# Fewer attention transfers, the work at the seam of two layers in another order, in a fused attention and expert kernel

### What does this kernel compute?

```python
# q, k, v: (4, 8, 576, 64); x has N = 2304 rows of 512; all float32
rel = pos[:, None] - pos[None, :]                    # attention over a window of 64
scores = where((rel >= 0) & (rel < 64), q @ k.T / 8, -1e9)
x = softmax(scores) @ v                              # heads joined: 2304 x 512
h = x @ w_in                                         # 512 x 2048
x = (h * (1 / (1 + exp(-1.702 * h)))) @ w_out        # 2048 x 512
noisy = x @ w_gate + log1p(exp(x @ w_noise)) * noise # 8 experts
top2 = the two largest of noisy; weights = softmax over the two
out[rows of e] += weight * (relu(x[rows of e] @ w1[e]) @ w2[e])   # 512 x 1024, 1024 x 512
```

### What was edited?

- An attention step asks for k in two transfers (before: four) and for v in three (before: four). q comes for two steps at once, in two transfers (before: two for each step). ScalarE asks for the first k and v.
- In the beginning six weight blocks are split instead of eight, from the first step on. The gate's weights are asked for at the end of the first group, and TensorE waits for them ahead of the first routing product instead of ahead of the dense layer.
- In the dense layer the transposes and products of the attention sit at two places per pair of chunks instead of more.
- At the seam SyncE asks for the rows of the experts (before: ScalarE), the routing of the last two groups sits earlier, and the turned rows have two buffers.

```diff
-BEGUN = 8
+BEGUN = 6
...
-    q_v = q.rearrange("b (c two) (g t p) d -> b c two g p t d", two=2, g=GROUPS, p=TP)
+    q_v = q.rearrange("b h (g t p) d -> b g t p h d", g=GROUPS, p=TP)
...
-        q_raw = [row(f"q_raw{i}", [TP, 2, P]) for i in range(2)]
+        q_raw = [row(f"q_raw{i}", [TP, 2, 2 * P]) for i in range(2)]
...
-        xr = row("xr", [P, DM])
+        xr = [row(f"xr{i}", [P, DM]) for i in range(2)]
...
+        def load_x(eng, idx):
+
+            after(eng, xe_turned, idx - 1)
+            after(eng, meta_taken, idx - 1)
+            row = eng.value_load(row_of[0:1, idx:idx + 1], min_val=0, max_val=E * CAP - P)
+            load_rows(eng, row, idx % 2, x_loaded[idx % 2])
...
+        def load_q(eng, duo):
+
+            b, g, c = step_of(2 * duo)
+            after(eng, qk_turned, 2 * duo - 2)
+            for t in range(2):
+                eng.dma_start(q_raw[duo % 2][:, t].rearrange("p (h d) -> p h d", h=4), q_v[b, g, t][:, 2 * c:2 * c + 4]).then_inc(q_loaded[duo % 2], 16)
+
+        def load_k(eng, n):
+            b, g, c = step_of(n)
+            par, start = n % 2, g * AG
+            after(eng, qk_turned, n - 1)
+            for t in range(2):
+                first_row = start - QB + t * P
+                skipped = QB if first_row < 0 else 0
+                eng.dma_start(by_head(k_raw[par])[skipped:P, t], k_v[b, c, :, first_row + skipped:first_row + P].rearrange("h p d -> p h d")).then_inc(k_loaded[par], 16)
+
+        def load_v(eng, n):
+            b, g, c = step_of(n)
+            par, start = n % 2, g * AG
+            after(eng, attended, n - 1)
+            for w in range(GB):
+                first_row = start + (w - 1) * QB
+                skipped = QB if first_row < 0 else 0
+                eng.dma_start(v_win[par][skipped:P, w], v_v[b, c, :, first_row + skipped:first_row + P].rearrange("h p d -> p h d")).then_inc(v_loaded[par], 16)
...
-            load_qk(0)
-            load_qk(1)
-            load_v(0)
+            load_q(sp, 0)
+            load_q(sp, 1)
             load_w(0)
             load_w(1)
-            load_qk(2)
-            load_v(1)
+            load_k(sp, 2)
+            load_v(sp, 1)
             load_w(2)
             load_w(3)
             for i in range(PER_GROUP + LEAD):
                 if i < PER_GROUP + 1:
-                    load_qk(i + 3)
+                    if i % 2 == 0:
+                        load_q(sp, i // 2 + 2)
+                    load_k(sp, i + 3)
                 if i >= 3:
-                    load_v(i - 1)
-                if i >= 2:
+                    load_v(sp, i - 1)
+                if 2 <= i < BEGUN + 2:
                     load_w(i + 2)
-            load_v(PER_GROUP + 1)
-            for k in range(DC):
-                rows_k = slice(k * Q, (k + 1) * Q)
-                sp.dma_start(wg[rows_k, :, 0:E], w_gate.rearrange("(k c i) e -> k i c e", k=DC, c=DC)[k]).then_inc(wg_loaded, 16)
-                sp.dma_start(wg[rows_k, :, E:LG], w_noise.rearrange("(k c i) e -> k i c e", k=DC, c=DC)[k]).then_inc(wg_loaded, 16)
-            sp.dma_start(noise_sb[:], noise.rearrange("(t p) e -> p t e", p=P)).then_inc(noise_loaded, 16)
+            load_v(sp, PER_GROUP + 1)
...
+                    if pair == PER_GROUP - 1:
+                        for k in range(DC):
+                            rows_k = slice(k * Q, (k + 1) * Q)
+                            sp.dma_start(wg[rows_k, :, 0:E], w_gate.rearrange("(k c i) e -> k i c e", k=DC, c=DC)[k]).then_inc(wg_loaded, 16)
+                            sp.dma_start(wg[rows_k, :, E:LG], w_noise.rearrange("(k c i) e -> k i c e", k=DC, c=DC)[k]).then_inc(wg_loaded, 16)
+                        sp.dma_start(noise_sb[:], noise.rearrange("(t p) e -> p t e", p=P)).then_inc(noise_loaded, 16)
...
-            for e in range(E):
-                for b in range(WB):
-                    load_block(e, b)
+            for b in range(7):
+                load_block(0, b)
+            sp.wait_ge(out_zeroed, ZEROED)
+            sp.wait_ge(x2_scattered, (LAST - 1) * KT * 16)
+            sp.wait_ge(tabled, 1)
+            load_x(sp, 0)
+            load_x(sp, 1)
+            for b in range(7, 12):
+                load_block(0, b)
+            sp.wait_ge(x2_scattered, LAST * KT * 16)
+            sp.wait_ge(tabled, 2)
+            load_x(sp, 2)
+            for b in range(12, WB):
+                load_block(0, b)
+            for b in range(RAWS):
+                load_block(1, b)
+            sp.wait_ge(x2_scattered, NG * KT * 16)
+            sp.wait_ge(tabled, 3)
+            load_x(sp, 3)
+            for t in range(ET):
+                load_x(sp, ET + t)
+            for b in range(RAWS, WB - RAWS):
+                load_block(1, b)
+            for e in range(1, E):
+                more = e < E - 1
+                idx = (e + 1) * ET
+                if more:
+                    load_x(sp, idx)
+                    load_x(sp, idx + 1)
+                load_block(e, WB - RAWS)
+                load_block(e, WB - RAWS + 1)
+                if more:
+                    load_x(sp, idx + 2)
+                load_block(e, WB - RAWS + 2)
+                load_block(e, WB - RAWS + 3)
+                if more:
+                    load_x(sp, idx + 3)
+                    load_block(e + 1, 0)
+                    load_block(e + 1, 1)
+                    load_x(sp, idx + 4)
+                    for b in range(2, WB - RAWS):
+                        load_block(e + 1, b)
...
                 norm(n)
-                if n >= 1:
-                    low_of_weights(n - 1)
+                if n < BEGUN:
+                    low_of_weights(n)
...
+            load_k(act, 0)
+            load_k(act, 1)
+            load_v(act, 0)
+            nc.scalar.preload_act_table_set("exp_and_others")
...
-                if n >= LEAD:
-                    high_of_weights(n - 2)
+                if n < BEGUN:
+                    high_of_weights(n)
...
-                        if c == 5:
-                            act.wait_ge(out_zeroed, ZEROED)
-                            act.wait_ge(x2_scattered, (LAST - 1) * KT * 16)
-                            act.wait_ge(tabled, 1)
-                            load_x(0)
-                            load_x(1)
-                        if c in (8, 10):
-                            high_of_x(c // 2 - 4)
-                        if c == FC - 2:
-                            act.wait_ge(x2_scattered, LAST * KT * 16)
-                            act.wait_ge(tabled, 2)
-                            load_x(2)
+                        if c in (10, 11, 15):
+                            high_of_x({10: 0, 11: 1, 15: 2}[c])
...
-            high_of_x(2)
             nc.scalar.preload_act_table_set("natural_log_exp_and_others")
             high_of_h(0, 0)
-            high_of_h(0, 1)
             for t in range(GT):
                 copy_x2T(LAST, t)
+            high_of_h(0, 1)
+            soften(LAST)
             high_of_h(0, 2)
-            high_of_h(0, 3)
-            soften(LAST)
-            high_of_h(0, 4)
-            high_of_h(0, 5)
             second(LAST)
-            high_of_h(0, 6)
-            high_of_h(0, 7)
+            for f in range(3, HC):
+                high_of_h(0, f)
             act.wait_ge(tabled, 3)
             act.wait_ge(x2_scattered, NG * KT * 16)
-            load_x(3)
-            load_x(4)
+            load_x(act, 4)
             high_of_x(3)
             high_of_x(4)
...
-                if more and f == 0:
-                    load_x(idx)
-                    load_x(idx + 1)
...
-                        if c in (7, 9):
-                            turn_x((c - 7) // 2)
-                        if c in (8, 10):
-                            low_of_x(c // 2 - 4)
-                        if c == 12:
+                        if c == 9:
                             second_table()
+                        if c in (9, 10, 14):
+                            turn_x({9: 0, 10: 1, 14: 2}[c])
+                        if c in (10, 11, 15):
+                            low_of_x({10: 0, 11: 1, 15: 2}[c])
             SPREAD = {9: (soften,), 11: (choose, assign), 13: (place, weigh)}
-            CLOSE = {7: (soften,), 9: (choose,), 10: (assign,), 11: (weigh,), 12: (place,)}
+            CLOSE = {5: (soften,), 6: (choose,), 7: (assign,), 8: (place, weigh)}
             for g in range(NG):
                 mlp(g)
             copy_y(LAST)
-            turn_x(2)
-            low_of_x(2)
-            for f in range(4):
-                low_of_h(0, f)
+            low_of_h(0, 0)
+            low_of_h(0, 1)
             soften(LAST)
+            choose(LAST)
+            low_of_h(0, 2)
+            assign(LAST)
+            low_of_h(0, 3)
+            weigh(LAST)
+            place(LAST)
             low_of_h(0, 4)
-            choose(LAST)
-            assign(LAST)
             low_of_h(0, 5)
-            place(LAST)
-            weigh(LAST)
+            other_tables()
```

(131 more changed lines are left out.)

57 lines of the change are left out of this document (25 added, 32 removed).

### Where does the old version spend its time?

The page is one execution under the profiler, slowest core; times in us unless marked ns, Lnnn a source line. Parts: engine busy times, 40 slices in busy tenths (PEclk is TensorE's granted clock), DMA queues, the critical chain, the costliest instruction groups (busy, mean ns, idle before and its releaser), DMA issues. The chain is left out here.

```text
span 1080.1 us, 17308 instructions
## 1 busy us (share of the span) xinstructions
PE 995.0 (92%) x5952; PEld 892.2 (83%) x5952; DVE 471.3 (44%) x1190; ACT 389.5 (36%) x957; POOL 316.4 (29%) x343
## 2 busy tenths in 40 slices
PE   3539999999999999999998878999999999999995
PEld 2428888888888898898897867989898989999994
DVE  2414544454355445544335235564535353636220
ACT  2525544344454443444343203332323242414120
POOL 2425630003003002002225231324343443434342
PEclk9759999999999999999999899999999999999998
DMA  3344522224224323112123133544635354545311
GB/s 93 96 96 100 130 76 63 54 61 129 71 79 127 82 50 100 42 31 88 40 69 130 49 125 99 154 144 130 182 105 178 102 174 122 156 133 148 112 51 63
DMA packets 169962, 108.96 MB, mean 101 GB/s; under 512 B 106636, under 2 KB 144524, under 8 KB 169872
## 3 DMA queue, kind: packets, MB, share of 16 engines
q1 hardware_dynamic: 131792, 68.37, 23.2%
q0 software_dynamic: 9280, 28.62, 7.6%
q10 hardware_dynamic: 28800, 10.83, 4.3%
HBM read 82.75 MB, written 27.10 MB: 102 GB/s over the span
## 5 line engine op out<-in xcount | busy, mean ns | idle before, releaser
L1539 PE MATMUL bank<-xe,W 128*128 128x320 f32 (+2 forms) x1536 | 233.6, 314 | 14.8 <-DVE xe L1165 10.8
L1539 PEld LDWEIGHTS bank<-xe,W 128*128 128x128 f32 x1536 | 231.2, 192 | 17.3 <-issue 12.3
L1415 PE MATMUL bank<-xs,W 128*128 128x384 f32 x1152 | 224.9, 343 | 8.5 <-DMA wg<-moe_w_noise 8.5
L1432 PE MATMUL bank<-W,gs 128*128 128x512 f32 x864 | 224.7, 405 | 3.0 <-DVE gs L1047 3.0
L1553 PE MATMUL bank<-W,he 128*128 128x512 f32 x960 | 220.0, 390 | 1.6 <-DVE y_sb L1186 1.6
L1553 PEld LDWEIGHTS bank<-W,he 128*128 128x128 f32 x960 | 179.6, 188 | 39.2 <-DVE y_sb L1186 2.4
L1415 PEld LDWEIGHTS bank<-xs,W 128*128 128x128 f32 x1152 | 199.2, 190 | 10.1 <-DMA wg<-moe_w_noise 8.9
L1432 PEld LDWEIGHTS bank<-W,gs 128*128 128x128 f32 x864 | 156.8, 189 | 36.7 <-DVE gs L1047 3.5
L584 POOL TENSOR_TENSOR prob<-prob,rden 128x384 f32<-128x384 f32 x48 | 39.8, 829 | 355.3 <-DVE rden L1024 355.3
L853 ACT ACTIVATE he<-bank 128x640 fp32r<-128x640 f32 (+2 forms) x72 | 46.2, 645 | 245.6 <-PE bank L1539 242.8
L614 POOL TENSOR_TENSOR W<-raw,W 128x512 fp32r<-128x512 f32 x72 | 93.6, 1303 | 135.4 <-ACT W L816 135.3
(11 more groups left out here) (151 smaller groups left out, 838.3 us busy)
## 6 DMA issues: line engine op xcount, KB each, us to landing
raw<-moe_w SPq DMA_DIRECT2D x128, 256.0 KB, 2.7
xg<-x_by_expert ACTq DMA_DIRECT2D x160, 64.0 KB, 2.5
v_win<-v SPq DMA_DIRECT2D x160, 48.0 KB, 2.2
k_raw<-k SPq DMA_DIRECT2D x160, 32.0 KB, 1.9
q_raw<-q SPq DMA_DIRECT2D x96, 48.0 KB, 1.9
out<-zeros SPq DMA_DIRECT2D x12, 384.0 KB
raw<-moe_w_in SPq DMA_DIRECT2D x16, 256.0 KB, 3.3
raw<-moe_w_out SPq DMA_DIRECT2D x16, 256.0 KB, 3.0
```

The costliest lines, as they stand in the source:

```text
L1415: ins = nc.tensor.matmul(h_ps[c % 2][:, 0:TG], w_in_s[:, wl, c, d], xs[g % 2][:, xl, d], start=(d == 0 and wl + xl == 0), stop=(d == DC - ...
L1432: ins = nc.tensor.matmul(y_ps[t][:], gs[c % 2][:, gl, t * P:(t + 1) * P], w_out_s[:, wl, c], start=(c == 0 and gl + wl == 0), stop=(c == F ...
L1539: ins = nc.tensor.matmul(hb_ps[u % 2][:, at_b * 512:at_b * 512 + c1 - c0], w1_s[:, wl, f // DC, d, f % DC * P:(f % DC + 1) * P], xe[e % 2] ...
```

### What were the times without the change?

| | |
|---|---|
| time, median of 3 runs | 1083.91 us (1081.68 to 1084.46) |
| the profiled execution's own time | 1081.98 us |
| its span | 1080.1 us |
| TensorE matmuls busy | 995.0 us, 92% |
| VectorE, ScalarE, GpSimd busy | 471.3, 389.5, 316.4 us |
| TensorE busy from 0 to 100 us | 49.1 us |
| TensorE busy from 100 to 460 us | 360.0 us |
| TensorE busy from 580 to 700 us | 102.2 us |
| granted clock, 40 to 80 us | 0.50 to 0.52 |
| granted clock, 580 to 600, 600 to 640, 640 to 700 us | 0.91, 0.91, 0.94 |
| granted clock, 100 to 580 us | 1.00 |

### Faster or slower?

The kernel now needs 6.3% less time.

| | before | after |
|---|---|---|
| time, median | 1083.80 us (1081.68 to 1084.46, 4 runs) | 1015.25 us (1014.20 to 1016.85, 4 runs) |
| ratio | | 0.9372, 95% interval 0.9352 to 0.9392 |
| the profiled execution, time and span | 1081.98 and 1080.1 us | 1014.20 and 1012.5 us |
| TensorE matmuls busy | 995.0 us, 92% | 975.0 us, 96% |

TensorE's idle time within the span fell from 85.1 to 37.5 us, and its busy time fell by 20.0 us for the same 5952 matmuls.

What follows compares the result with a forecast made beforehand. TensorE was taken as the limit from 100 to 580 us, leaving gains only at the beginning and the seam: 1083.9 - 27 (beginning) - 9 (seam waits) - 3 (clock) + 1 (new places) = 1046 us, range 1035 to 1061.

Steps and rivals of the forecast that it cites:

- The beginning goes by SyncE's queue: Beginning: SyncE's queue sets the pace, 6.47 us per step in eleven transfers; seven transfers would take about 4.2 us.
- The first dense product should then start at 50 to 56 us: End of the beginning: the first dense product was to start at 50 to 56 us instead of 80.81.
- the last of 71 transfers at 43 us: SyncE's queue in the beginning: 71 transfers instead of 124, at 0.6 us each 43 us, compute a few us later.
- The term of 27 us for the beginning: Start to first dense product: 27 us gained by fewer SyncE transfers and the gate's weights leaving the path.
- The terms for the seam: Dense layer to experts: about 9 us of waits and 3 us of clock gained, 1 us added in the sum.
- two of them, 13.8 us: Seam: TensorE waited 10.8 us for split rows of x and 3.0 us for the gate's low part; about 9 recoverable.
- TensorE to be busy all the time up to 580 us: From 100 to 580 us: TensorE is the limit, always busy at full clock, so the change earns nothing there.
- The 1 to 2 us for the new places of the routing: New places of ranks and routing: they may cost 1 to 2 us.
- The dense groups and the later experts should keep their time: Dense groups and later experts: no change in time expected, since TensorE's work is the same.
- the strongest way to a slower kernel: Experts: SyncE asks for weight blocks too late, 6 us at each of seven, ending at 1088 us; slower had chance 0.03.

### Why the change gained 68.6 us, and why I forecast 38

**The main cause is shown: SyncE's issuing paced the beginning.** Before, one attention step took eleven transfers and 6.47 us of SyncE's queue, while compute could do a step in 3.84 us. With seven on average, 3.6 us, compute sets the pace, and the first dense product came at 46.03 instead of 80.81 us. The fewer transfers alone, added to the kernel before, took it from 1084.15 to 1062.04 us; with the transfers of the changed kernel cut up as before, all else changed, it took 1036.58 us, 21.3 us more.

**The second part is the gate's weights.** They were requested last and TensorE waited for them ahead of the dense layer, though the first routing product came a group later. That wait put back alone cost 11.7 us (1026.95).

**The third is the seam between the dense layer and the experts.** The last dense group and the stretch up to expert 1 shrank by 26.3 us. Of these, 18.0 us were idle time of TensorE (20.2 before, 2.2 after) and 8.3 us busy time that came back with the clock. With the experts' rows requested by ScalarE as before the kernel took 19.1 us more (1034.36), with the routing of the last group late 10.3 us more (1025.51), with both 27.4 us more (1042.67), 24.6 of it in these two stretches. Not all of that is what the change removed. With ScalarE issuing and the routing of the group before the last kept early, TensorE waited 4.8 us at that group's rank products, about 7 us with the clock, where neither kernel waits over 0.4 us. About 18 of the 26.3 us are shown by undoing the two. The rest, with a wait of 2.9 us for split rows ahead of expert 0's first products and its clock, goes to the parts of the seam that were never undone: the earlier routing of the group before the last, the earlier turning of the first rows and the second buffer. Which of them did it stays open.

What the forecast had wrong are the sizes of its terms. By the profiles it fell short by 15.3 us in the last group and the seam (11 expected, 26.3 measured), by 10.6 us in the beginning (27 and 37.6), and by 3.7 us in the other dense groups (nothing expected). Point by point:

- *"The beginning goes by SyncE's queue"* was right. *"The first dense product should then start at 50 to 56 us"* was mis-sized: it came at 46.03. I had put the last of 71 transfers at 43 us and compute 7 to 13 us behind it. In fact the last of the 71 was issued at 48.85 us, later than I said, although the later ones took 0.5 us each and not 0.6: SyncE stood some 8 us in all, waiting for TensorE to take earlier q, k and v out of their buffers. But the first dense product needs only the v of attention step 7, the 65th transfer, issued until 43.51 us, and it came 2.5 us behind that. The last six are for steps that are woven into the dense layer. So the time from the queue to the product was the part mis-sized, and that the queue's estimate of 43 us fits the 65th transfer is luck.
- *The term of 27 us for the beginning* should have been 37.6. Beside the 34.8 us of the start itself, 2.8 us came up to the end of group 0. Of these 2.3 were busy time, 1.9 of it in the first twelve matmuls, which took 2.34 us instead of 4.21 as the dense layer now begins at full clock.
- *The terms for the seam, 9 us of waits and 3 us of clock, less 1 for new waits,* made 11 us; 26.3 were measured. The mechanism was right. The waits gave 18.0 us, not 9. I summed two of them, 13.8 us, and left out 4.0 us on the hidden rows he in the same view of 575 to 705 us:

```profile
PE bank L1539 <- DVE he L1170: 4.0, 3, 1.7
```

  I took TensorE to be busy all the time up to 580 us, where it waited 2.4 us at the routing in the last group. And I allowed for a third of the waits to stay, where 0.2 us stayed on the split rows. The clock gave 8.3 us, not 3: for the same 353 matmuls of the stretch after the dense layer TensorE was busy 66.21 us before and 59.62 after, 6.6 us, and another 1.7 us came back in the last group. The 1 to 2 us for the new places of the routing did not appear: TensorE waits 2.0 us there in the last group, 0.4 of them at the rank products, and 2.4 before.
- *"The dense groups and the later experts should keep their time"* was wrong by a little for the dense groups. Groups 1 to 4 took 347.66 us before and 344.01 after, 0.9 us a group, with 2262 and 2261 matmuls and the clock at 1.00 in both. In the five runs that kept the new places of the attention, groups 1 to 3 took 87.1 us each; with the places of before (new transfers alone) they took 87.9. No run changed the places alone, so that cause is argued, not shown.
- For the later experts it was right to 0.03 us, and with it fell the strongest way to a slower kernel: SyncE stops for scatters and turned rows, but no weight block came too late.
- About 4.5 us of the beginning stay open. Transfers and gate's weights, each undone alone, moved the end of group 0 by 23.5 and 9.6 us of 37.6. Each is one profile, and the end of group 0 differed by up to 4.1 us between four profiles with the same code there, so the rest is not clear of that spread. The weights split from the first step on, six blocks instead of eight, and the first k and v by ScalarE were not tried by themselves.

The waits counted here lay where TensorE was the limit before and behind them. There they came back nearly whole (18.0 of 20.2 us at the seam), with the clock on top.

### What carries over to other kernels?

Where a queue's timeline is packed from one loop step to the next, count its transfers per step and compare that pace with the fastest step that the trace shows anywhere; the second is what the loop fell to here, 3.85 us. Keep transfers off an engine whose results another engine waits for: five of them held ScalarE for over 2 us. When one part of a change is undone, check in the trace that the loss it brings back is one that the kernel before had. When waits on the limiting engine are summed, take all of the stretch, and add what the lower clock costs from the busy time of equal work.

### What did the runs show of the hardware?

- A transfer took its issuer 0.4 to 0.7 us, and that hardly follows its size: q of 48 KB 0.46 to 0.50 us before, q of 96 KB 0.51 us after, v of 48 KB 0.61 us before and of 64 KB 0.50 us after, a weight block of 256 KB 0.60 us before and 0.47 us after, a piece of the gate's weights of 4 KB 0.43 us. Landing changed little too: v of 48 and of 64 KB both took 2.2 us, k of 32 KB 1.9 and of 64 KB 2.2 us. The Trainium skill, *DMA: Bandwidth & Descriptors*, section *Issuing engines are not separate DMA queues*, says that issuing on several engines at once saves only the issuing time, "which is usually small relative to the DMA itself". For one transfer the trace agrees, 0.5 us against 2.2. Summed over a queue it was not small here: landings overlap, the issuer's times don't, and eleven of them paced each attention step at 6.47 us.
- The same 353 matmuls at the seam ran at a granted clock of 0.92 with 14.75 us of waits between them and at 1.00 with 0.21 us. Both levels (1.2 and 2.4 GHz) show in the same twelve matmuls: 4.21 us after the wait of 8.47 us, 2.34 us without one. The Trainium skill, *TensorE: Matmul & The Clock Gate*, section *What's actually happening*, states that the default is the throttled state and activity releases it; the trace agrees: before the change the granted clock was 0.50 from 60 to 80 us, where TensorE was busy for 4.83 of 20 us, and 1.00 from 100 to 460 us, where it was busy throughout.
- The beginning was not equal in kernels with the same code of the beginning. Group 0 ended at 135.18 us in the changed kernel and at 134.79 with ScalarE requesting the rows, but at 138.92 and 138.16 in the two with the last routing late. The six score products of an attention step took 0.83 us near 20 us in the first two and 1.49 us in the last two, so the clock was still low there. As each has one profile, it stays open whether this goes from execution to execution or with the edit.
